# Routed expert layers behind a linear attention: the order of the experts set by early counts, and one expert tile computed during the last routing

## The diff under test

- Two full sets of 12 pieces are still split ahead of the expert stage. The first set is expert 0's (into slot 1). The second set is that of the expert, among 1 to 7, with the most tokens in the first twelve chunks; its number is read from counts that TensorE sums after chunk 12 (`counts`), and its pieces are loaded from chunk 14 on, so that the last two are split after chunk 24.
- That expert has turn 0, expert 0 has turn 1, the others follow in order. The turns are computed by small VectorE operations spread over chunks 12 to 17 (`pick_first`, `turns_a` to `turns_e`), not after the routing. Every expert has at least one tile.
- The first tile is the first 128 rows of the chosen expert. It is loaded after chunk 22's routing has been issued (`load_first_x`), transposed ahead of the last chunk's logits, and its `up` and `down` (`first_up`, `first_down`) are issued while the last two chunks are routed; the ranks of those chunks are taken between the products of `first_up`. If that expert had fewer than 128 tokens, a tile of expert 0 takes its place. The 34 products of `ident` are gone.
- ScalarE takes both halves of the first tile's ReLU. All eight fills of zeros are issued by SyncE, each with two register loads, two ahead of the last scatters' landing and six behind it.

```diff
-WARM = 34
 # SyncE, attention: 24 chunks written out
+                if n == FIRST + 2:
+                    sp.wait_ge(s.first_ok, 1)
+                    expert = sp.value_load(first_expert[0:1, 0:1], min_val=0, max_val=E - 1)
+                    raw_piece(FIRST, expert)
+                if n < FIRST:
+                    raw_piece(n, None)
+                elif n >= FIRST + 2:
+                    raw_piece(n - 1, expert)
+            raw_piece(NT - 1, expert)
...
+            def fill(turn, done):
+                e = sp.value_load(turn_expert[0:1, turn:turn + 1], min_val=0, max_val=E - 1)
+                row = sp.value_load(fill_row[0:1, bass.ds(e, 1)], min_val=0, max_val=(E + 1) * REG - P)
                 sp.dma_start(x_sorted[bass.ds(row, P), :], zeros[:, :]).then_inc(done, 16)
...
+            for turn in range(2):
+                fill(turn, s.fill_in)
             for c in range(XT):
                 sp.wait_ge(s.x_out[c], 16 * B // 2)
-            sp.wait_ge(s.xg_in[1], 16)
+            fill(2, s.fill2_in)
+            for turn in range(3, E):
+                fill(turn, s.fills_in)
             load_raw(2, True)
 # GpSimd, after the last batch
+            for m in (NT - 2, NT - 1):
+                first_experts(m)
             for c in range(LAST, NC):
                 scatter_x(B - 1, c, B)
 # VectorE, attention
+                    if n == FIRST:
+                        pick_first()
+                    if FIRST < n <= FIRST + 5:
+                        (turns_a, turns_b, turns_c, turns_d, turns_e)[n - FIRST - 1]()
 # ScalarE
+            def load_first_x():
+                act.wait_ge(s.turns_ok, 1)
+                for c in range(FIRST):
+                    act.wait_ge(s.x_out[c], 16)
+                row = act.value_load(first_tile_row[0:1, 0:1], min_val=0, max_val=(E + 1) * REG - P)
+                act.dma_start(xg_first[:, :], x_sorted[bass.ds(row, P), :]).then_inc(s.xg_in[0], 16)
...
+            act.wait_ge(s.up_done, 2)
+            act.activation(hs[0][:, 0:512], bank[1][:, :], ACT.Relu).then_inc(s.relu_a, 1)
+            act.activation(hs[0][:, 512:1024], bank[2][:, :], ACT.Relu).then_inc(s.relu_v, 1)
+            act.wait_ge(s.fill_rows_ok, 1)
+            a_hT(0, 0, True)
+            for c in range(XT):
+                act.wait_ge(s.x_out[c], 16 * B // 2)
             act.wait_ge(s.rows_ok, 1)
-            act.wait_ge(s.fills_in, 16 * (E - 1))
+            act.wait_ge(s.fill_in, 32)
             load_x(1, 1)
+            act.wait_ge(s.fill2_in, 16)
             next_x(2, 0)
...
+            act.wait_ge(s.fills_in, 16 * (E - 3))
             next_x(3, 1)
 # TensorE
+                if group in (1, B):
+                    for m in range(1 + g):
+                        pe.matmul(counts, allb[:, :], hot[par][:, m, :], start=(m == 0), stop=(m == g))
...
-            rows_logits(NT - 1, (NT - 1) % 2, False)
-            ranks(NC - LAST, B)
...
+            def first_up():
+                sl = pe.value_load(first_slot[0:1, 0:1], min_val=0, max_val=1)
+                pe.wait_ge(s.split_lo, 3 * PIECES)
+                pe.wait_ge(s.xlo_done, 1)
+                for half in range(2):
+                    for k in range(KD):
+                        if half == 0 and k == KD - 1:
+                            ranks(NC - LAST, B)
+                        cols = slice(F1 * k + 512 * half, F1 * k + 512 * half + 512)
+                        w = [w_sb[:, bass.ds(sl, 1), 0, kind, cols].rearrange("p o f -> p (o f)") for kind in range(2)]
+                        last = three(bank[1 + half][:, :], xhi_first[:, k, :], xlo_first[:, k, :], w[0], w[1], k == 0, k == KD - 1)
+                last.then_inc(s.up_done, 1)
+            def first_down():
+                sl = pe.value_load(first_slot[0:1, 0:1], min_val=0, max_val=1)
+                pe.wait_ge(s.split_lo, 4 * PIECES)
+                pe.wait_ge(s.hTlo_done, 2)
+                for k in range(KF1):
+                    if k == KF1 - 2:
+                        x_pose(1, 1, 0, False)
...
             x_pose(0, 0, 0, True)
+            rows_logits(NT - 1, (NT - 1) % 2, False)
+            pe.sem_inc(s.up_done, 1)
+            pe.sem_inc(s.down_done, 1)
+            pe.wait_ge(s.turns_ok, 1)
+            first_up()
+            h_pose(0, 0, True)
+            first_down()
             pe.wait_ge(s.placed, 1)
-            for i in range(SLOT_TILES - 1):
+            for i in range(1, SLOT_TILES - 1):
```

More of the change, by code:

```diff
@@ L99, in build @@
         tile_row = keep("tile_row", [P, NI], I32)
+        pos_i = [keep(f"pos_i{i}", [P, NC], I32) for i in range(3)]
+        first_expert = keep("first_expert", [P, 1], I32)
+        first_tile_row = keep("first_tile_row", [P, 1], I32)
+        first_slot = keep("first_slot", [P, 1], I32)
         fill_row = keep("fill_row", [P, E], I32)
@@ L129, in build @@
         maskf = at("maskf", [P, C], F32)
+        r_in0_at = at_end()
         r_in = two(at, "r_in", [P, G, C])
+        k_in0_at = at_end()
         k_in = two(at, "k_in", [P, G, C])
@@ L157, in build @@
         att_end = at_end()
+        x_first, _ = arena(nc, big_end())
+        xg_first = x_first("xg_first", [P, DX], F32)
+        split_first, _ = arena(nc, r_in0_at)
+        xhi_first = split_first("xhi_first", [P, KD, P], F32R)
+        split_first, _ = arena(nc, k_in0_at)
+        xlo_first = split_first("xlo_first", [P, KD, P], F32R)
         ex, ex_end = arena(nc, big_end() + 4 * D * NI)
@@ L183, in build @@
         iota_i = rt("iota_i", [P, NI], F32)
-        below = rt("below", [P, E, E], F32)
+        iota_m1 = rt("iota_m1", [P, NI], F32)
+        is_first = rt("is_first", [P, E], F32)
+        from_first = rt("from_first", [P, E], F32)
+        to_first = rt("to_first", [P, E], F32)
+        turn_of = rt("turn_of", [P, E], F32)
+        ahead = rt("ahead", [P, E, E], F32)
+        gap = rt("gap", [P, E], F32)
+        most = rt("most", [P, 1], F32)
+        rev_best = rt("rev_best", [P, 1], F32)
+        first = rt("first", [P, 1], F32)
+        first_1 = rt("first_1", [P, 1], F32)
+        pull = rt("pull", [P, 1], F32)
+        pull_first = rt("pull_first", [P, E], F32)
+        first_base = rt("first_base", [P, 1], F32)
+        pulled_at = rt("pulled_at", [P, 1], F32)
+        index = rt("index", [P, NI], F32)
         n_e = rt("n_e", [P, E], F32)
@@ L268, in build @@
             tables_ready = sem("tables_ready")
+            turns = sem("turns")
+            first_ok = sem("first_ok")
+            turns_ok = sem("turns_ok")
             table_T = sem("table_T")
@@ L301, in build @@
             fill_in = sem("fill_in")
+            fill2_in = sem("fill2_in")
             fills_in = sem("fills_in")
@@ L344, in build @@
             xg_in = [sem(f"xg_in{i}") for i in range(XG)]
-            raw0_in = [sem("raw0_in0"), sem("raw0_in1")]
+            raw0_in = [sem(f"raw0_in{i}") for i in range(4)]
             w_raw_in = [sem("w_raw_up_in"), sem("w_raw_down_in")]
@@ L350, in build, with piece, split_now @@
             x_out = [sem(f"x_out{c}") for c in range(XT)]
-        def piece(t, b, c, kind):
-            flat = t[:, :, :, :, :].rearrange("p s a h f -> p (s a) h f")
-            return flat[:, bass.ds(b, 1), kind, PIECE * c:PIECE * c + PIECE].rearrange("p o f -> p (o f)")
+        def piece(t, m, kind):
+            c = m % PIECES
+            return t[:, 1 - m // (2 * PIECES), m // PIECES % 2, kind, PIECE * c:PIECE * c + PIECE]
+        FIRST = 2 * PIECES
+        def split_now(n):
+            return [n] if n < FIRST else ([n - 2] if n >= FIRST + 2 else [])
         block = ctx.enter_context(nc.Block())
@@ L397, in load_v, with raw_piece @@
                 sp.dma_start(v_in[slot][:, :], vn[n]).then_inc(s.v_in_s[slot], 16)
[L399 to L415, removed]
+            def raw_piece(m, expert):
+                if m > 3:
+                    sp.wait_ge(s.split_lo, m - 3)
+                row = m if expert is None else expert * (2 * PIECES) + (m - FIRST)
+                sp.dma_start(piece(w_raw0, m, 1),
+                             w12[bass.ds(row, 1), :, :].rearrange("o p f -> p (o f)")).then_inc(s.raw0_in[m % 4], 16)
@@ L417, in _ @@
             load_rk(0, 0, True)
             load_v(0, 0, True)
[L419 to L426, removed]
+            expert = None
+            for n in range(NT):
+                if n < NT - 1:
+                    load_rk(n + 1, (n + 1) % 2, n == 0)
+                if n:
+                    load_v(n, n % 2, n < 2)
+                if n == FIRST + 2:
[6 more added lines that the diff above has]
+                    raw_piece(n - 1, expert)
@@ L501, in routing_tables @@
                 pool.memset(allb[:, :], 1.0).then_inc(s.ident_ok, 1)
-                pool.memset(below[:, :, :], 1.0).then_inc(s.ident_ok, 1)
-                pool.wait_ge(s.ident_ok, 6)
+                pool.wait_ge(s.ident_ok, 5)
                 pool.affine_select(out=ltri[:, :], in_=ltri[:, :], compare_op=ALU.is_gt, fill=0.0,
```

(132 more changed lines are left out.)

108 lines of the change are left out of this document (39 added, 69 removed).

## The computation

```python
# attention: B, H, S, D = 4, 8, 768, 48
y[:, :, t] = einsum('bhd,bhde->bhe', r_t, state + (u * k_t) v_t)
state = w * state + k_t v_t
# routed experts: N, D, E, F = 3072, 384, 8, 1024; x is the attention's output
expert_idx = argmax(x @ w_gate, axis=1)
for e in range(E):                       # every token goes to one expert
    h = maximum(x[mask_e] @ w1[e], 0)
    out[mask_e] = gate_w[mask_e] * (h @ w2[e])
# dense layer: d_ff = 2048
return elu(x @ w_in) @ w_out
```

## Where the time went without the edit

| | before |
|---|---|
| time, median of 3 runs | 893.02 us (891.3 to 894.51) |
| profiled execution | 892.58 us, span 890.9 us |
| TensorE busy | 859.4 us (96%) |
| VectorE busy | 408.4 us (46%) |
| ScalarE busy | 246.9 us (28%) |
| GpSimd busy | 401.1 us (45%) |
| chain that ended last: PE | 80% |
| chain that ended last: issue / POOL / DVE / DMA | 11% / 3% / 2% / 2% |
| mean granted TensorE clock | 0.993 |

### Profiler output for the unedited kernel

How to read it: one execution, slowest core, us unless ns; L and a number is a source line. 1 busy time by engine, 2 the same in 40 slices (tenths; PEclk the granted TensorE clock), 3 DMA queues, 4 the chain that set the end, 5 groups by cost and what they waited for, 6 DMA issues and landing times.

```text
span 890.9 us, 17035 instructions
## 1 busy us (share of the span) xinstructions
PE 859.4 (96%) x5339; PEld 780.2 (88%) x5339; DVE 408.4 (46%) x822; ACT 246.9 (28%) x513; POOL 401.1 (45%) x287
## 2 busy tenths in 40 slices
PE   6999998899999999999999999999999999999996
PEld 5988987788998998998988999999899998999995
DVE  7888886525543535444335553333333332233221
ACT  3333332122221221221223433332223232332231
POOL 7787885026753736446201333423422532423424
PEclk9999999899999999999999999999999999999999
DMA  6988993523544333255111000100100100000000
GB/s 183 240 234 248 251 264 131 180 105 126 177 155 139 116 107 137 91 185 188 42 54 54 18 19 1 54 19 1 46 27 0 44 27 0 35 0 0 36 2 36
DMA packets 48992, 83.98 MB, mean 94 GB/s; under 512 B 6816, under 2 KB 27040, under 8 KB 48544
## 3 DMA queue, kind: packets, MB, share of 16 engines
q1 hardware_dynamic: 35232, 59.80, 22.4%
q10 hardware_dynamic: 10624, 13.83, 4.7%
q0 software_dynamic: 3072, 9.46, 2.9%
HBM read 65.92 MB, written 17.15 MB: 93 GB/s over the span
## 4 chain that ended last, share of the span: by engine, by line
PE 80%; issue 11%; POOL 3%; DVE 2%; DMA 2%; SPq 1%; POOLq 0%; another core or an unknown queue 0%; ACT 0%; DVEq 0%; ACTq 0%
PE bank L1375 10%; PE bank L1377 10%; PE bank L1376 10%; PE bank L1453 5%; PE bank L1454 5%; PE bank L1455 5%; PE bank L1472 5%; PE bank L1473 5%; PE bank L1474 5%; PE bank L1400 3%; PE bank L1253 3%; PE bank L1298 2%; PE bank L1312 2%; PE bank L1287 2%; PE bank L1264 2%
## 5 line engine op out<-in xcount | busy, mean ns | idle before, releaser
L632 POOL TENSOR_TENSOR glo<-gf,ghi 128x512 fp32r<-128x512 f32 x96 | 124.0, 1292 | 303.1 <-ACT ghi L1196 303.0
L980 DVE TENSOR_SCALAR he<-he 128x512 f32<-128x512 f32 x96 | 41.0, 427 | 240.1 <-ACT he L1214 240.0
L1214 ACT ACTIVATE he<-bank 128x512 f32<-128x512 f32 x96 | 57.4, 598 | 252.6 <-PE bank L1455 252.6
L1472 PE MATMUL bank<-wout_hi,ghi 128*128 128x384 f32 x376 | 126.5, 336 | 0.3 <-issue 0.3
L1473 PE MATMUL bank<-wout_lo,ghi 128*128 128x384 f32 x376 | 126.2, 336 | 0.0
L1474 PE MATMUL bank<-wout_hi,glo 128*128 128x384 f32 x376 | 126.2, 336 | 0.0
L1453 PE MATMUL bank<-x2hi,win_hi 128*128 128x512 f32 x288 | 115.0, 399 | 0.0
L1454 PE MATMUL bank<-x2lo,win_hi 128*128 128x512 f32 x288 | 113.5, 394 | 0.0
L1455 PE MATMUL bank<-x2hi,win_lo 128*128 128x512 f32 x288 | 113.3, 393 | 0.0
L1375 PE MATMUL bank<-w_sb,hThi 128*128 x248 | 85.7, 346 | 2.5 <-issue 2.5
L1377 PE MATMUL bank<-w_sb,hTlo 128*128 x248 | 83.2, 335 | 0.0
(11 more groups left out here) (183 smaller groups left out, 1510.9 us busy)
## 6 DMA issues: line engine op xcount, KB each, us to landing
w_raw_up<-w SPq DMA_DIRECT2D x12, 768.0 KB, 6.0
w_raw_down<-w SPq DMA_DIRECT2D x12, 768.0 KB, 6.9
w_raw<-w SPq DMA_DIRECT2D x24, 256.0 KB
xg<-x_sorted ACTq DMA_DIRECT2D x31, 193.0 KB, 3.1
y_rows<-ye ACTq DMA_DIRECT2D x31, 192.5 KB, 2.6
k_in<-kT SPq DMA_DIRECT2D x48, 96.0 KB, 3.0
r_in<-rT SPq DMA_DIRECT2D x48, 96.0 KB, 3.1
kn_in<-kn SPq DMA_DIRECT2D x24, 192.0 KB
```

The costliest lines, as they stand in the source:

```text
L632: pool.tensor_tensor(glo[f % GS][:, :], gf[f % 2][:, :], ghi[f % GS][:, :].bitcast(F32), ALU.subtract).then_inc(s.g_lo, 1)
L1214: act.activation(he[f % 2][:, :], bank[1 + f % 2][:, :], ACT.Exp).then_inc(s.exp_done, 1)
L1472: pe.matmul(to, ghi[f % GS][:, rows], wout_hi[:, f, :], start=(f == 0), stop=False)
```

## Measured

New time over old: 0.9965, so close to no change.

The changed kernel took 888.44 us (median of 11 runs, 885.61 to 890.35), the kernel before 891.30 us (median of 11 on the same chip, 889.77 to 894.51): a ratio of 0.9965, with a 95% interval of 0.9953 to 0.9978, so about 3.1 us less. In another job the same two gave 0.9970 (0.9959 to 0.9982).

The account below looks back on a forecast made before the run. Between attention and expert stage the prediction saw waits, not work, as the bound, and later rounds bound by TensorE. 12.6 - 3 - 1 - 1.5 gave about 7 us won: 886 us, from 880.5 to 891.

Parts of the forecast that it names:

- faster by over 0.3%: Whole kernel: the outcome given a chance of 0.84, beside 0.10 for within 0.3% and 0.06 for slower by over 0.3%.
- The border would be 12.6 us shorter: Between attention and expert stage: tile 1's ReLU and transposes reached at 178 us, before at 190.6; 12.6 us won at best.
- The ranks would come 2 us later: Last ranks, behind six products of `first_up` at a granted clock of 0.50: 2 us later, scatter landed at 167.3 us.
- Tile 3's read would cost 3 us: Early expert stage: tile 3's read waits for SyncE's fills and meets the weight load (6.1 us); about 3 us given back.
- SyncE's eight fills would hold the read: Early expert stage: tile 3's read waits for SyncE's eight fills, part of the about 3 us given back.
- The low clock would cost 1 us: Between attention and expert stage: products at the low clock give back about 1 us.
- The attention would cost 1.5 us: Attention: additional small operations on busy VectorE and TensorE cost 1 to 2 us, entered as 1.5.
- The way to a slower end that was named: Chunks 12 to 17 cost 1 us each, and fills and reads hold tiles 1 to 3 back; end about 897 us.
- Later rounds stay as they are: Expert stage, all later rounds: bound by TensorE and unchanged.

## Looking back

### Why the prediction's time held, and where its steps did not

Predicted were 886 us, from 880.5 to 891, by this sum: 12.6 us won at the border of the two stages at best, 3 us given back by tile 3's read, 1 us by the clock, 1.5 us by the attention, so 7 us in all. Measured were 888.44 us, 2.9 us less than the 891.30 beside it (3.1 us by the ratio 0.9965). The way and the range held; the gain was less than half of what was forecast. Two things here are luck. The forecast started from 893.02 us, a median of three that stood 1.7 us above the later one of eleven, so 888.44 looks nearer to 886 than the gain is. And "faster by over 0.3%" was given 0.84; 0.35% was measured, and the interval (0.22 to 0.47%) lies across that line.

**The main cause of the measured outcome: the change takes tile 0 out of the chain at the border of the stages, worth 12.1 us in the trace up to the transposes of tile 1 (9.6 us beside a second trace of the kernel before, with one early load freed and the same time), and 8.2 us are given back in the very next round, 6.9 of them because tile 3's rows are read while 3 MB of weights are on the way.** The read took 7.8 us and TensorE waited 3.5 us for it. With the weight load held back until tile 3's rows had landed, and nothing else changed, the read took 2.4 us, the wait was gone and the kernel took 881.94 us, 0.9887 of the kernel before, where the change alone gave 0.9970 in the same job. That is 7.4 us by the ratios, and 6.9 us in the trace. Those 6.9 us are 3.5 of wait, 0.6 in the transposes behind it, 0.7 of issue, and 2.1 in the 24 products of tile 1's `down`. Most of what is left of the 8.2 us is there without the wait too: that round took 10.6 us, a later one 9.5.

Point by point:

- *The border would be 12.6 us shorter.* About right in size: 12.1 us by the chain of waits (177.6 against 189.7 us), with the attention's own delay in it, and 9.6 us beside a second trace of the kernel before, which reached the same point 2.4 us sooner. The path was another one. The forecast had tile 1 wait for the last scatter and its read, with tile 0's two products fitting ahead of that. In the trace tile 0 itself sets the pace: its `down` starts at 166.1 us after 2.9 us of wait for the low parts of its transposed hidden values, since VectorE works out the tile tables first, and runs 9 of its 24 products at the low clock. It ends at 172.3 us and tile 1's `up` starts at 172.6. The forecast had 172 by way of the read, and the read was as forecast: issued at 167.0 us, landed at 169.7, against 170.0. Two paths of nearly the same length hid the mistake, which is luck.
- *The ranks would come 2 us later, as `first_up` meets a clock of 0.50.* Wrong in its reason: the granted clock at 155 to 160 us was 1.00. The ranks came 1.3 us later (158.3 against 157.0 us), 0.8 of it with the logits ahead of them. The clock of 0.50 in the kernel before followed 2.8 us of idle time ahead of its last logits, and most of those were chance: in that second trace the wait was 0.8 us and the clock at 155 to 160 us was 1.00. In the changed kernel the transposes of tile 0's rows stand there and the wait is 0.3 us.
- *Tile 3's read would cost 3 us.* This is the term that was mis-sized. The mechanism was right, a read of some 6 us beside the weights; 7.8 us were measured, and 3.5 of wait. But what it cost is more than the wait: 6.9 us with the low clock behind it, where the forecast had 3 and 1 for the two, and the round as a whole was 8.2 us longer than the usual 9.5. With 13 products of the identity on TensorE ahead of the wait, the wait stayed and the time fell by 2 us (0.9949 against 0.9970): so much of it was the clock's.
- *SyncE's eight fills would hold the read.* Only by a detour. The read's issue is held by ScalarE's own order (179.6 us with slow fills, 179.3 with quick ones). But the fills, one every 1.9 us with two register loads each, push the weight load from 172.0 to 177.0 us, onto the read. With one register load each, and all eight ahead of the wait for the scatters, they went out every 1.25 us, the weights at 171.7 us, and the kernel took 883.65 us, 0.9914.
- *The low clock would cost 1 us.* It was at work twice, in tile 1's `down` behind the wait, where it cost 2 us, and in tile 0's at 166 us. There 9 products took 0.32 us each in place of 0.17 to 0.18, which makes an estimated 1.3 us.
- *The attention would cost 1.5 us.* It cost 2.4 us, 1.8 in the six chunks in which the turns are computed and 0.6 in the next (1.8 in five traces of the changed kernel and its variants, 2.6 in the sixth): VectorE's additional operations stand in its order between two chunks and on the chain of waits; no run was made without them. The way to a slower end that was named (1 us a chunk there, and tiles 1 to 3 held back by all that was won) was the right pair of dangers; the first came to 1.8 us of 6 and the second to two thirds. But its end was mis-added: six chunks at 1 us on top of 893 with nothing won make 899 us, and not 897.
- *Later rounds stay as they are.* Right: 4.0 us of lead at tile 2's transposes, 3.8 us at the end of the span.

By the Trainium skill, page "TensorE: Matmul & The Clock Gate", section "Part 1: The HAM clock gate (the "warmup" mystery)", the throttled clock is the default and activity releases it. The runs agree: after 3.5 us of idle time the products took 0.52 us, and behind the filler products 0.33.

### What to carry to other kernels

When work is taken out of the chain ahead of a stage, look at what the stage does in its first rounds: transfers that used to hide under the longer start now stand beside each other, and a small read that is issued just behind a large prefetch can wait for most of it (7.8 us in place of 2.4 here). Order the prefetch behind the reads that the next rounds need; here one wait was worth more than twice the change itself. And price an exposed wait of TensorE with the clock behind it: here 3.5 us of wait came to 6.9.

### What the runs showed that was not expected

- A register load on SyncE costs about 0.6 us in a row of small transfers: fills with two loads each went out every 1.87 us, with one every 1.25 us. The Trainium skill states a floor of about 600 ns for a `tensor_load` (page "DMA: Bandwidth & Descriptors", section "Latency and other measured facts"). The whole step agrees with it, but the trace of the changed kernel lists its TENSOR_LOAD instructions themselves with 0.27 to 0.43 us, and register operations and a check behind each; the trace decides.
- Delaying a 3 MB weight load by 5.7 us cost nothing: issued at 182.7 us, it was first used by GpSimd at 193.7, 11 us later, and the kernel was the fastest of all.
- The first two chunks vary from run to run by up to 4.3 us (the second chunk's logits start at 25.6 to 29.9 us). That is more than the whole gain of this change, so single traces have to be compared from one point of the program to another, not by their spans.
